# Scores of the next attention unit taken inside a unit's mix, in a fused attention and two-layer feed-forward kernel

## What was changed

- **Scores move into the mix.** Only unit 4 keeps a score of its own (step 3). The score of every later unit `e + 1` is taken inside the mix of unit `e`, between `mix_state` and `mix_scores`. It goes into banks 6 and 7 (`score_banks`): bank 6 is `hid[1]`, in which the up products of odd steps stand, bank 7 is the one that layer 1 left free.
- **New waits on TensorE.** The mix first waits for the next unit's scaled k and r; the score waits for `h_read`, ScalarE's reading of bank 6; the `up` of the step behind the mix, which writes bank 6, waits for `masked`, VectorE's masked copy. A turn no longer waits for the unit just before it, but for the one two before; that of unit 5 waits for unit 4's mask.
- **The places change.** Mixes stand at even steps, four apart: 4, 6, 8, 10 for units 4 to 7 (as before), -2, 2, 6, 10 for the others. Turns stand two steps before the mix of the unit ahead: 2, 3, 5, 7 for units 4 to 7, then -7 (LATER, for unit 8) or -8, and -4, 0, 4. The splits of x move to steps 5, 6, 12, 12.
- **VectorE.** `mask(e + 1)` stands in the mix's step ahead of `keep_state(e)`; in the step of a LATER turn the scaling comes ahead of the diagonal's sum.

```diff
-    def place(m, turns, later, splits):
+    def place(m, turns, later, mixes, splits):
...
-            beside[SCORE][at + 1], beside[MIX][at + 2] = e, e
+            assert mixes[i] % 2 == 0
+            beside[MIX][start + mixes[i]] = e
...
-    place(1, [2, 4, 6, 8], [1, 2, 3], [8, 9, 12, 12])
+    beside[SCORE][3] = UNITS
+    place(1, [2, 3, 5, 7], [1, 2, 3], [4, 6, 8, 10], [8, 9, 12, 12])
     for m in range(2, BLOCKS):
-        place(m, [-3, 0, 3, 6], [], [4, 5, 10, 11])
+        place(m, [-7 if m == 2 else -8, -4, 0, 4], [0] if m == 2 else [], [-2, 2, 6, 10], [5, 6, 12, 12])
...
+        def score_banks(e):
+            return banks_of(e) if e <= UNITS else (6, 7)
...
-                if e >= UNITS:
+                if e == UNITS:
                     pe.wait_ge(y_made, e)
                     pe.wait_ge(state_made, kept(e))
+                elif e > UNITS:
+                    pe.wait_ge(y_made, e - 1)
+                    pe.wait_ge(state_made, kept(e - 1))
+                    if e == UNITS + 1:
+                        pe.wait_ge(masked, e)
...
-            def mix(e):
+            def mix(e, s):
                 half_loaded(pe, v_loaded, e)
+                if e + 1 < ALL:
+                    pe.wait_ge(k_scaled, e + 2)
+                    pe.wait_ge(r_scaled, e + 2)
                 mix_state(e)
+                if e + 1 < ALL:
+                    pe.wait_ge(h_read, s + 2)
+                    score(e + 1)
                 mix_scores(e)
...
                 after(pe, h_read, n * N1 + f - 1)
+                if f % 2 and n * N1 + f - 3 in beside[MIX]:
+                    e = beside[MIX][n * N1 + f - 3]
+                    if e + 1 < ALL:
+                        pe.wait_ge(masked, e + 2)
...
-                    if beside[MIX].get(s, LEAVING) < LEAVING:
-                        keep_state(beside[MIX][s])
+                    if s in beside[MIX]:
+                        e = beside[MIX][s]
+                        if e + 1 < ALL:
+                            mask(e + 1)
+                        if e < LEAVING:
+                            keep_state(e)
...
+                        scale(beside[LATER][s])
                         sum_diagonal(beside[LATER][s])
-                        scale(beside[LATER][s])
```

More of the change, by code:

```diff
@@ L61, in attention_ffn_kernel @@
     beside = [{} for _ in range(5)]
-    def place(m, turns, later, splits):
+    def place(m, turns, later, mixes, splits):
         for i in range(UNITS):
-            e, at = m * UNITS + i, (m - 1) * N1 + turns[i]
-            beside[LATER if i in later else TURN][at] = e
-            beside[SCORE][at + 1], beside[MIX][at + 2] = e, e
-            beside[SPLIT].setdefault((m - 1) * N1 + splits[i], []).append(e)
-    place(1, [2, 4, 6, 8], [1, 2, 3], [8, 9, 12, 12])
+            e, start = m * UNITS + i, (m - 1) * N1
+            beside[LATER if i in later else TURN][start + turns[i]] = e
+            assert mixes[i] % 2 == 0
+            beside[MIX][start + mixes[i]] = e
+            beside[SPLIT].setdefault(start + splits[i], []).append(e)
+    beside[SCORE][3] = UNITS
+    place(1, [2, 3, 5, 7], [1, 2, 3], [4, 6, 8, 10], [8, 9, 12, 12])
     for m in range(2, BLOCKS):
-        place(m, [-3, 0, 3, 6], [], [4, 5, 10, 11])
+        place(m, [-7 if m == 2 else -8, -4, 0, 4], [0] if m == 2 else [], [-2, 2, 6, 10], [5, 6, 12, 12])
     MAIN = 2 * D
@@ L509, in score @@
                         rows, cols = slice(q * HP, q * HP + D), slice(i * T, (i + 1) * T)
-                        to = bank[banks_of(e)[q]][cols, g * T:(g + 1) * T]
+                        to = bank[score_banks(e)[q]][cols, g * T:(g + 1) * T]
                         last = nc.tensor.matmul(to, kT_of(e)[rows, g, cols], rT[rows, e % 2, g, cols],
@@ L623, in layer1 @@
                     if s in beside[MIX]:
-                        mix(beside[MIX][s])
+                        mix(beside[MIX][s], s)
                     down(n, f)
@@ L980, in mask @@
                     dve.wait_ge(diagonals_set, e - UNITS + 1)
-                scored_at = both(banks_of(e), 0, PAIRS * T).rearrange("p q (g t) -> p q g t", g=PAIRS)
+                scored_at = both(score_banks(e), 0, PAIRS * T).rearrange("p q (g t) -> p q g t", g=PAIRS)
                 nc.vector.copy_predicated(scores_of(e), earlier, scored_at).then_inc(masked, 1)
```

## The program it belongs to

```python
def _attn_ref(r, k, v, w, u):                      # r, k, v: 4 x 8 x 768 x 48
    B, H, S, D = r.shape
    state = np.zeros((B, H, D, D)); y = np.zeros_like(r)
    for t in range(S):
        kt, vt, rt = k[:, :, t], v[:, :, t], r[:, :, t]
        cur = np.einsum('bhd,bhe->bhde', u[None] * kt, vt)
        y[:, :, t] = np.einsum('bhd,bhde->bhe', rt, state + cur)
        state = w[None, :, :, None] * state + np.einsum('bhd,bhe->bhde', kt, vt)
    return y
...
x = attn_out.transpose(0, 2, 1, 3).reshape(3072, 384)
x = square(relu(x @ w_in)) @ w_out                 # 384 -> 2048 -> 384
return ((x @ w_a) * (x @ w_b)) @ w_out2            # 384 -> 1536 -> 384
```

## The kernel as it stood

| | us |
|---|---|
| median of 3 runs | 955.36 (954.57 to 955.36) |
| the profiled execution | 954.9 |
| its span, first to last instruction | 953.2 |
| from 30 to 110 us (most of block 0's steps) | PE busy 78.7 of 80 |
| from 110 to 430 us (most of layer 1) | PE busy 318.6 of 320 |
| from 430 to 953 us (mostly layer 2) | PE busy 516.1 of 523 |

### Its profile

The page is one execution under the profiler, slowest core; times in us unless marked ns, Lnnn a source line. Parts: engine busy times, 40 slices in busy tenths (PEclk is TensorE's granted clock), DMA queues, the critical chain, the costliest instruction groups (busy, mean ns, idle before and its releaser), DMA issues.

```text
span 953.2 us, 16399 instructions
## 1 busy us (share of the span) xinstructions
PE 938.5 (98%) x7079; PEld 792.5 (83%) x7079; DVE 384.1 (40%) x552; ACT 288.8 (30%) x491; POOL 129.3 (14%) x124
## 2 busy tenths in 40 slices
PE   8999999999999999999999999999999999999997
PEld 6877887878887888788888888888888888888886
DVE  7777555455455454434552222222222222222221
ACT  3443332332332233335452212212222222222121
POOL 6345233133133222100000000000000000000000
PEclk9999999999999999999999999999999999999999
DMA  9937362304304111003340002002002002001001
GB/s 164 177 88 129 64 149 28 67 35 67 67 34 68 35 33 51 2 18 125 91 134 8 1 1 67 0 1 67 1 1 67 1 1 67 1 0 34 1 1 34
DMA packets 106167, 47.08 MB, mean 49 GB/s; under 512 B 78317, under 2 KB 104558, under 8 KB 106094
## 3 DMA queue, kind: packets, MB, share of 16 engines
q1 hardware_dynamic: 99360, 41.30, 19.7%
q10 hardware_dynamic: 6734, 4.72, 2.2%
HBM read 32.25 MB, written 9.44 MB: 44 GB/s over the span
## 4 chain that ended last, share of the span: by engine, by line
PE 95%; SPq 2%; DVE 1%; DMA 1%; ACT 1%; issue 0%; ACTq 0%; DVEq 0%
PE banks L719 10%; PE banks L720 10%; PE banks L718 10%; PE banks L604 8%; PE banks L605 7%; PE banks L608 7%; PE banks L588 7%; PE banks L590 7%; PE banks L589 7%; PE banks L734 5%; PE banks L733 5%; PE banks L737 5%; PE banks L486 2%; PE banks L540 1%; PE banks L527 1%; PE banks L511 1%
## 5 line engine op out<-in xcount | busy, mean ns | idle before, releaser
L1092 DVE TENSOR_TENSOR g_raw<-banks,g_raw 128x512 f32<-128x512 f32 x72 | 49.8, 692 | 284.6 <-PE banks L720 284.6
L719 PE MATMUL banks<-xT,weights 128*128 128x512 f32 x360 | 141.1, 392 | 0.0
L720 PE MATMUL banks<-xT,weights 128*128 128x512 f32 x360 | 141.0, 392 | 0.0
L718 PE MATMUL banks<-xT,weights 128*128 128x512 f32 x360 | 140.2, 389 | 0.0
L1005 DVE TENSOR_TENSOR g_lo<-g_raw,g_hi 128x512 fp32r<-128x512 f32 x96 | 82.2, 856 | 128.4 <-ACT g_hi L764 128.4
L604 PE MATMUL banks<-g_hi,weights 128*128 128x512 f32 x288 | 118.4, 411 | 0.0
L764 ACT ACTIVATE g_hi<-g_raw 128x512 fp32r<-128x512 f32 x96 | 60.7, 633 | 172.0 <-PE banks L608 160.6
L588 PE MATMUL banks<-xT,weights 128*128 128x512 f32 x288 | 112.4, 390 | 0.3 <-DVE xT L1010 0.3
L605 PE MATMUL banks<-g_hi,weights 128*128 128x512 f32 x288 | 112.6, 391 | 0.0
L590 PE MATMUL banks<-xT,weights 128*128 128x512 f32 x288 | 112.1, 389 | 0.0
L589 PE MATMUL banks<-xT,weights 128*128 128x512 f32 x288 | 112.1, 389 | 0.0
(11 more groups left out here) (116 smaller groups left out, 1253.1 us busy)
## 6 DMA issues: line engine op xcount, KB each, us to landing
rkv<-in_v SPq DMA_DIRECT2D x24, 192.0 KB, 5.1
x_dram<-x SPq DMA_DIRECT2D x6, 768.0 KB, 3.8
xT<-x_dram SPq DMA_DIRECT2D x6, 768.0 KB, 5.4
result<-x SPq DMA_DIRECT2D x20, 192.0 KB, 2.9
xT<-y_pad SPq DMA_DIRECT2D x22, 144.0 KB, 2.7
stage<-in_moe_w_out SPq DMA_DIRECT2D x16, 192.0 KB, 3.2
rkv<-in_k SPq DMA_DIRECT2D x12, 192.0 KB, 3.9
rkv<-in_k SPq DMA_DIRECT2D x24, 96.0 KB, 3.9
```

The source lines that it names most:

```text
L718: nc.tensor.matmul(dst, hi, xT[:, q, HI, kt, :], start=(kt == 0), stop=False)
L719: nc.tensor.matmul(dst, hi, xT[:, q, LO, kt, :], start=False, stop=False)
L720: last = nc.tensor.matmul(dst, lo, xT[:, q, HI, kt, :], start=False, stop=(kt == KT - 1))
```

## A guess before measuring

TensorE, busy 98% of the span and 95% of the chain, was taken to bound the kernel. Joined scores -11.8, block 0 waits gone -1.1 and a new stall +1.5 sum to -11.4: 955.36 becomes 944.0 us, range 941.6 to 949.0.

## On the chip

The kernel now needs 0.92% less time.

| | before | after |
|---|---|---|
| median, us | 955.18 (954.57 to 955.36, 4 runs) | 946.42 (945.2 to 947.14, 4 runs) |
| span of the profiled execution | 953.2 | 944.6 |

The ratio is 0.9908, 95% interval 0.9896 to 0.992: 8.8 us faster. 944.0 was forecast (11.4 faster), with a range of 941.6 to 949.0.

The account below looks back on a forecast made before the run.

Parts of the forecast that it names:

- Joined scores, -0.62 per unit: 19 scores (units 5 to 23) move into mixes, covering a 0.24 wait: -0.62 us each, -11.8 together.
- Rivals 1 and 2: In the mix: 1, the wait before L552 stays, 948.6, 7%; 2, the edges come along, 951.2, 5%.
- Rival 3: A scaled operand or mask is late every time, by 0.2 to 0.4 per unit: 948 to 952; 4%.
- The rule that spoke against it: Matmul start-to-start never below about 25 ns, so joining scores would save only 5.5 us in all.
- Added waits on TensorE, 0: The mix's, score's and next up's new waits are already satisfied, the mask with 2 us left: cost 0.
- Rival 4: Slower: the up behind each mix waits for bank 6's mask in VectorE's queue; 957.3 or more, 3%.
- The turn of unit 5, +1.5: Block 0, behind down of step 3: TensorE stands still 1.44 plus some 0.1 for unit 4's mask; bounds 0.8 to 1.9.
- "Block 0, what goes", -1.1: Three scores behind LATER turns no longer wait for scaling: 0.37 us each, -1.1 together.
- "Other queues, cost 0": GpSimd's products, made later behind the previous unit's state, SP's loading and ScalarE's work delay nothing: 0.
- The margin of 0.1 for the scaling: Block 0: VectorE scales ahead of the sum, 0.47 earlier, more than the mix's would-be 0.37 wait.
- "up to 0.4 comes back per unit": Block 0: if GpSimd stretches VectorE's work (squares of 1.51 against 0.69), up to 0.4 us of the gain is lost.
- the forecast's own range: Whole kernel: 941.8 to 946.5 us for the forecast itself, without the rivals, given 79%.

Follow-up runs that it names:

- the kernel with small products: Changed kernel with GpSimd's three products of units 6, 7 and 8 made for one head of eight; 943.33 us, ratio 0.9869.
- the early turns: Changed kernel with the turns of units 6, 7 and 8 between up and down instead of behind down; 943.48 us, ratio 0.9875.
- the kernel with the mask ahead of the split: Turns of units 6 to 8 ahead of down, unit 4's mask ahead of step 3's square, plus that mask ahead of step 2's split; 941.88 us, ratio 0.9861.
- GpSimd's order: Kernel with the mask ahead of the split, plus GpSimd's two products for the next unit's diagonal ahead of the decayed state; 942.43 us, ratio 0.9868.

## Afterwards

### Why the prediction was right, and where it was off

- **Joined scores, -0.62 per unit.** Right in mechanism, low in size: -0.70. The pace inside a mix is 0.46 to 0.49 per burst and not 0.49 throughout, and the covered wait is worth 0.32, not 0.24, by the score moved behind; the rest of the 0.70, 0.38, is edges saved. The wait ahead of L552 is gone, and a mix's step takes 6.19 to 6.20 where 6.27 was expected. Over 19 units it made 1.5 us more than the term.
- **Rivals 1 and 2** fall by the same rows: 0.46 from L523 to L552, 0.49 from L539 to L523. Rival 3 holds for three mixes of block 0 and for no other.
- **The rule that spoke against it** was read by records: 0.46 / 32 = 14 ns. But a burst is 16 fp32 matmuls of two records each, and by matmul it is 0.46 / 16 = 29 ns. The Trainium skill ("TensorE: Matmul & The Clock Gate", section "Wait — 56ns, not 53.3ns?") says that start to start never drops below about 25 ns. By record the trace goes below that, by matmul it does not, and no run here shows which of the two is meant. So the 5.5 us worked out from it rested on the count of records, and my "the trace does not agree with it" said too much.
- **Added waits on TensorE, 0.** Right in the steady blocks: no `up` waits for the mask, and steps are 4.08 with or without it. Rival 4 falls.
- **The turn of unit 5, +1.5.** Right: 1.56 of idle in the profiled execution, step 4 longer by 1.76. Not seen: in some executions it is nearly 2.0, with the clock falling behind it.
- **"Block 0, what goes", -1.1, and "Other queues, cost 0".** Here the prediction failed, though its range held. The margin of 0.1 for the scaling was computed with VectorE's queue as it stood before. I had written that GpSimd might stretch VectorE there and "up to 0.4 comes back per unit"; it was 0.56, 1.07 and 1.56 in three pairs of steps. I had worked out that GpSimd's decayed state would wait for VectorE's state, and asked only whether its products would be late. They were not; they landed on VectorE's split and square, which took 1.77 and 1.50 for 0.96 and 0.69, and VectorE, in block 0, was what the next mix waited for. Likewise the sum behind the scaling was counted as 0.47 gained, without the mask that waits for the sum; a further 0.58 in steps 11 and 12 goes with that order.

The errors have opposite signs. The joined scores made 1.5 us more than their term, block 0 cost 4.0 more than its terms (5.5 instead of 1.5), and 0.4 was lost before the steps began. Together that is 2.9 less gain in the span than forecast, against 2.8 measured; by the medians it is 2.6. The range was right in part by luck: its upper end was made for rival 1 and part of rival 3, and 946.42 lies within 0.1 of the end of the forecast's own range (946.5) only because one error made up for a third of the other.

One reading beside the sum was wrong as well. Layer 2 is not more than half of the time: the last `down` of layer 1 starts its last matmuls at 495.67 of 953.2, so 48% is left.

### What to carry to other kernels

Small matmuls between large ones cost their edges (here 0.38 us per visit) besides their own 0.46; put them together, and put an independent burst between a burst and the one that waits for its result. When a chain on GpSimd is made to wait for something later, ask not only who waits for it but what VectorE does in the place where it will now run. The price of a pipeline's new shape is paid in its first round: look at the unit where it starts, and at the stage whose helper engine is full, with its own trace and not the steady one's.

### What the runs showed of the hardware that was not expected

TensorE's clock fell to its lower level after stalls inside an otherwise dense stretch. In the changed kernel's two profiles the stall ahead of unit 5's turn was 1.56 with no fall and 1.99 with one; in the kernel with small products 1.94 with one; with the early turns 1.83 and with the score behind the mix's scores 1.87, both with none. The same happened in the start phase of the kernel with the mask ahead of the split, behind an idle time of 2.35:

```profile
26.73 0.77 PE L594 MATMUL banks<-x,stage 112*128 112x128 f32 x2 [2.35 <-ACT x L801]
27.29 0.64 PE L595 MATMUL banks<-x,stage 112*128 112x128 f32 x2
```

There the granted clock is 0.50 to 0.53 from 26 to 32 us, and that execution took 944.95 against 941.2 to 942.0 of its other three. The profiled execution with GpSimd's order as well (945.51 against 942.0 to 942.5) has a fall too, behind an idle time of 3.55. What a fall costs beside the stall shows in step 4: 10.81 with 1.99 and a fall, 9.13 with 1.83 and none, so about 1.5 us. It comes in some executions and not in others, and makes a kernel's runs spread.
